# Attention, experts and a dense layer on one core: x of expert tiles 8 to 30 turned by DMA instead of TensorE

## The edit

From tile 8 on x is turned as h is. VectorE splits the words of `x_row` into two planes of 16 bits (`x_halves`, one buffer), a DMA transposes them into `xT_halves` (two buffers), and ScalarE joins the planes into `h_row` and copies them to the PSUM bank that TensorE used to write. VectorE splits x of tile t+3 at the end of its tile t. Tiles 0 to 7 are turned by TensorE as before. The loop of tiles begins one tile later; the ring of gathered rows has 6 places instead of 7, and SyncE stores the tiles up to 24 (before: 23) ahead of the row of tile 5. The order of DMA issues of SyncE is new.

```diff
-RING = 7
+RING = 6
-LOOPED = BY_PE + 2
+LOOPED = BY_PE + 3
+X_BY_PE = LOOPED
...
+            x_halves = x_first[:, F // DM, :].bitcast(U16).rearrange("p (half f) -> p half f", half=2)
+            xT_halves = sb("xT_halves", [P, 2, 2, DM], U16, where=room)
...
 # SyncE
-            for t in range(FIRST + RING, 2 * NT):
+            for t in range(FIRST + RING, 2 * NT + 1):
                 store_tile(t)
...
+            def turn_x_halves(t):
+                sp.wait_ge(x_split, t - X_BY_PE + 1)
+                if t - 2 >= X_BY_PE:
+                    sp.wait_ge(x_joined, 2 * (t - 2 - X_BY_PE) + 1)
+                sp.dma_start_transpose(xT_halves[:, t % 2]..., x_halves...).then_inc(x_halves_turned, 16)
...
+            turn_x_halves(X_BY_PE)
+            load_next_row(X_BY_PE + 2)
+            turn_halves(BY_PE + 2)
+            load_next_row(X_BY_PE + 3)
+            turn_x_halves(X_BY_PE + 1)
+            turn_x_halves(X_BY_PE + 2)
+            for t in range(LOOPED, TILES - 1):
                 turn_halves(t)
+                if t + 4 < TILES:
+                    if t + 4 > 2 * NT:
+                        store_tile(t + 4)
+                    load_next_row(t + 4)
+                if t + 3 < TILES:
+                    turn_x_halves(t + 3)
 # ScalarE
+            def xT_of_halves(t, odd):
+                at = (t - X_BY_PE) * 2
+                act.wait_ge(x_halves_turned, 16 * (t - X_BY_PE + 1))
+                nc.scalar.copy(row_words[:, 0], xT_halves[:, odd]).then_inc(x_joined, 1)
+                act.wait_ge(xT_lo_ready, t)
+                act.wait_ge(x_joined, at + 1)
+                nc.scalar.copy(xT_bank, h_row[:, 0:DM]).then_inc(x_joined, 1)
+                act.wait_ge(h_done, t + 1)
+                act.wait_ge(x_joined, at + 2)
+                nc.scalar.copy(xT_hi[:].rearrange("p c m -> p (c m)"), xT_bank).then_inc(xT_hi_ready, 1)
             def tile(t, odd):
                 halve(t)
-                xT_out(t + 1)
+                if is_later(t + 1, X_BY_PE):
+                    xT_of_halves(t + 1, 1 - odd)
+                else:
+                    xT_out(t + 1)
                 hT_of_halves(t - 1, 1 - odd)
 # VectorE
+            def split_x(t, half, uses):
+                dve.wait_ge(x_row_loaded[half], 16 * uses)
+                if is_later(t, X_BY_PE + 1):
+                    dve.wait_ge(x_halves_turned, 16 * (t - X_BY_PE))
+                nc.vector.tensor_copy(x_halves, x_row[:, half, :].bitcast(U16)...).then_inc(x_split, 1)
...
+            split_x(X_BY_PE, *row_of(X_BY_PE))
+            y_out(BY_PE - 1)
+            tile(BY_PE + 2, BY_PE % 2)
+            split_x(X_BY_PE + 1, *row_of(X_BY_PE + 1))
+            split_x(X_BY_PE + 2, *row_of(X_BY_PE + 2))
+            with dve.Fori(0, (TILES - 3 - LOOPED) // 2) as j:
                 for i in range(2):
                     t = j * 2 + (LOOPED + i)
+                    half, uses = row_of(LOOPED + i + 3)
                     y_out(t - 3)
                     tile(t, (LOOPED + i) % 2)
+                    split_x(t + 3, half, j + uses)
 # TensorE
             def tile(t, odd):
                 older, newer = weights_of(t - 2), weights_of(t)
                 first_of(t, newer)
-                turn_x(t + 1, half, uses)
                 second_of(t - 2, odd, older, free_after=t - 3)
```

More of the change, by code:

```diff
@@ L191, in build @@
             h_halves = sb("h_halves", [P, 2, 2, BANK], U16, where=room)
+            even_hT_halves = sb("even_hT_halves", [P, 2, 2, BANK], U16, where=room)
             y_row = sb("y_row", [P, DM], where=room)
-            even_hT_halves = sb("even_hT_halves", [P, 2, 2, BANK], U16, where=room)
             odd_hT_halves = x_first[:, 0:F // DM, :].rearrange("p r d -> p (r d)").bitcast(U16).rearrange("p (b half f) -> p b half f", b=2, half=2)
             hT_halves_of = [even_hT_halves, odd_hT_halves]
+            x_halves = x_first[:, F // DM, :].bitcast(U16).rearrange("p (half f) -> p half f", half=2)
+            xT_halves = sb("xT_halves", [P, 2, 2, DM], U16, where=room)
         with ExitStack() as room:
@@ L242, in build @@
         h_half_done = sem("h_half_done"); halved = [sem(f"halved{i}") for i in range(2)]; halves_turned = [sem(f"halves_turned{i}") for i in range(2)]; joined = [sem(f"joined{i}") for i in range(2)]
-        h_joined = sem("h_joined"); hT_hi_ready = sem("hT_hi_ready"); hT_lo_ready = sem("hT_lo_ready")
+        h_joined = sem("h_joined"); x_split = sem("x_split"); x_halves_turned = sem("x_halves_turned"); x_joined = sem("x_joined"); hT_hi_ready = sem("hT_hi_ready"); hT_lo_ready = sem("hT_lo_ready")
         y_ready = sem("y_ready"); y_stored = sem("y_stored")
@@ L454, in _, with load_next_row @@
                 load_row(t)
-            for t in range(FIRST + RING, 2 * NT):
+            for t in range(FIRST + RING, 2 * NT + 1):
                 store_tile(t)
[L457 to L462, removed]
-                load_row(t)
-            for t in range(TILES - FIRST, TILES - 1):
-                turn_halves(t)
+            def load_next_row(t):
+                if t - ROWS < X_BY_PE:
+                    sp.wait_ge(x_turned, t - ROWS + 1)
+                else:
+                    sp.wait_ge(x_split, t - ROWS - X_BY_PE + 1)
+                load_row(t)
+            def turn_x_halves(t):
+                sp.wait_ge(x_split, t - X_BY_PE + 1)
+                if t - 2 >= X_BY_PE:
+                    sp.wait_ge(x_joined, 2 * (t - 2 - X_BY_PE) + 1)
+                sp.dma_start_transpose(xT_halves[:, t % 2].rearrange("p a (c m) -> p (a c) m", m=P), x_halves.rearrange("p a f -> p (a f)")).then_inc(x_halves_turned, 16)
+            for t in range(FIRST + ROWS, X_BY_PE):
+                load_next_row(t)
+            turn_halves(BY_PE)
+            load_next_row(X_BY_PE)
+            turn_halves(BY_PE + 1)
+            load_next_row(X_BY_PE + 1)
+            turn_x_halves(X_BY_PE)
[5 more added lines that the diff above has]
+            for t in range(LOOPED, TILES - 1):
+                turn_halves(t)
+                if t + 4 < TILES:
[4 more added lines that the diff above has]
+                    turn_x_halves(t + 3)
             for t in range(TILES - 3, TILES):
@@ L673, in _ @@
                 fetch(source_of(2), c)
-            gather_tiles(FIRST + 2 * RING, 2 * NT)
+            gather_tiles(FIRST + 2 * RING, 2 * NT + 1)
             pool.wait_ge(second_lo, len(SECOND))
@@ L678, in _ @@
             load_weights(source_of(2), 2, source_of(3))
-            gather_tiles(2 * NT, 2 * NT + 3)
+            gather_tiles(2 * NT + 1, 2 * NT + 4)
             load_weights(source_of(3), 3, source_of(4))
-            gather_tiles(2 * NT + 3, TILES)
+            gather_tiles(2 * NT + 4, TILES)
             for e in range(4, E):
@@ L898, in _ @@
             tile(BY_PE + 1, (BY_PE + 1) % 2)
-            with act.Fori(0, (TILES - 2 - LOOPED) // 2) as j:
+            store_row(BY_PE - 1)
+            tile(BY_PE + 2, BY_PE % 2)
+            with act.Fori(0, (TILES - 3 - LOOPED) // 2) as j:
                 for i in range(2):
@@ L903, in _ @@
                     tile(t, (LOOPED + i) % 2)
-            store_row(TILES - 5)
-            tile(TILES - 2, TILES % 2)
+            for t in range(TILES - 3, TILES - 1):
+                store_row(t - 3)
+                tile(t, t % 2)
             store_row(TILES - 4)
@@ L1191, in xT_out, with row_of @@
                 lo_part(xT_lo, xT_bank, xT_hi).then_inc(xT_lo_ready, 1)
+            def split_x(t, half, uses):
+                dve.wait_ge(x_row_loaded[half], 16 * uses)
+                if is_later(t, X_BY_PE + 1):
+                    dve.wait_ge(x_halves_turned, 16 * (t - X_BY_PE))
+                nc.vector.tensor_copy(x_halves, x_row[:, half, :].bitcast(U16).rearrange("p (f half) -> p half f", half=2)).then_inc(x_split, 1)
+            def row_of(t):
+                return (t - FIRST) % ROWS, (t - FIRST) // ROWS + 1
             def tile(t, odd):
@@ L1206, in _ @@
             tile(BY_PE + 1, (BY_PE + 1) % 2)
-            with dve.Fori(0, (TILES - 2 - LOOPED) // 2) as j:
+            split_x(X_BY_PE, *row_of(X_BY_PE))
+            y_out(BY_PE - 1)
+            tile(BY_PE + 2, BY_PE % 2)
+            split_x(X_BY_PE + 1, *row_of(X_BY_PE + 1))
+            split_x(X_BY_PE + 2, *row_of(X_BY_PE + 2))
+            assert (TILES - 3 - LOOPED) % 2 == 0 and ROWS == 2
+            with dve.Fori(0, (TILES - 3 - LOOPED) // 2) as j:
                 for i in range(2):
                     t = j * 2 + (LOOPED + i)
+                    half, uses = row_of(LOOPED + i + 3)
                     y_out(t - 3)
                     tile(t, (LOOPED + i) % 2)
-            y_out(TILES - 5)
-            tile(TILES - 2, TILES % 2)
+                    split_x(t + 3, half, j + uses)
+            for t in range(TILES - 3, TILES - 1):
+                y_out(t - 3)
+                tile(t, t % 2)
             y_out(TILES - 4)
@@ L1609, in first_of, with tile @@
```

(9 more changed lines are left out.)

## The computation

```python
for e in range(E):                                  # E = 8
    for k in range(2):
        mask = top2[:, k] == e
        ...
        h = np.maximum(x[mask] @ w1[e], 0.0)        # 512 -> 1024
        out[mask] += top2_w[mask, k, None] * (h @ w2[e])   # 1024 -> 512
```

## The kernel as it stood

| | |
|---|---|
| time, median of 3 runs | 748.91 us |
| time of the profiled execution | 750.08 us |
| its span in the profile | 748.3 us |
| TensorE busy (matmul) | 731.3 us, 98% |
| ScalarE busy | 330.1 us, 44% |
| VectorE busy | 287.8 us, 38% |
| GpSimd busy | 358.2 us, 48% |
| mean granted clock of TensorE | 0.999 |
| longest wait of TensorE in the expert tiles: for a load of `x_row` | 2.0 us, once |
| share of the DMA engines' time, 205 to 245 us / 245 to 305 us | 0.92 / 0.68 |

### One profiled run, no edit

How to read it: one execution, slowest core, us unless ns; L and a number is a source line. 1 busy time by engine, 2 the same in 40 slices (tenths; PEclk the granted TensorE clock), 3 DMA queues, 4 the chain that set the end, 5 groups by cost and what they waited for, 6 DMA issues and landing times.

```text
span 748.3 us, 13152 instructions
## 1 busy us (share of the span) xinstructions
PE 731.3 (98%) x4307; PEld 596.1 (80%) x4308; DVE 287.8 (38%) x640; ACT 330.1 (44%) x518; POOL 358.2 (48%) x306
## 2 busy tenths in 40 slices
PE   8899999989999999999999999999999999999998
PEld 7677767878888888888788887888888888888886
DVE  5777571213333333333332332464433233332223
ACT  4788752122665565564564655262222222212221
POOL 8598826599999984949859914201120011000000
PEclk9999999999999999999999999999999999999999
DMA  9999746997989874757868734440121000010001
GB/s 185 233 249 254 235 143 213 362 314 190 208 256 234 221 217 133 215 157 196 217 177 227 208 84 132 166 154 14 44 56 58 1 28 28 0 56 0 1 0 57
DMA packets 129080, 110.75 MB, mean 148 GB/s; under 512 B 97800, under 2 KB 101040, under 8 KB 129008
## 3 DMA queue, kind: packets, MB, share of 16 engines
q1 hardware_dynamic: 111008, 58.71, 31.3%
q0 software_dynamic: 12464, 43.79, 19.3%
q10 hardware_dynamic: 5568, 7.72, 2.9%
HBM read 75.24 MB, written 23.59 MB: 132 GB/s over the span
## 4 chain that ended last, share of the span: by engine, by line
PE 88%; DMA 5%; DVE 2%; ACT 2%; issue 1%; POOL 1%; ACTq 0%; SPq 0%; POOLq 0%; DVEq 0%
PE p L1561 39%; PE p L1680 6%; PE p L1682 6%; PE p L1681 6%; PE p L1695 6%; PE p L1697 6%; PE p L1696 6%; DMA x_ring<-x_tokens,token_of 3%; PE p L1361 2%; DMA x_by_tile<-x_ring 2%; PE p L1546 2%; PE p L1381 1%; PE p L1350 1%; PE p L1452 1%; DMA x_row<-x_by_tile 1%
## 5 line engine op out<-in xcount | busy, mean ns | idle before, releaser
L607 POOL TENSOR_TENSOR w_lo<-stage,w_hi 128x1024 fp32r<-128x1024 f32 x56 | 134.9, 2410 | 1.6
L696 POOL DMA_INDIRECT y_pick<-y_by_tile,slots x20 | 19.1, 955 | 167.3 <-PE p L1667 140.0
L1561 PE MATMUL p<-w_hi,xT_hi 128*128 x240 | 94.6, 394 | 0.6 <-DVE xT_lo L1168 0.4
L1561 PE MATMUL p<-w_lo,xT_hi 128*128 x240 | 93.6, 390 | 0.0
L1561 PE MATMUL p<-w_hi,xT_lo 128*128 x240 | 93.5, 389 | 0.0
L924 ACT COPY f_h<-p 128x512 f32<-128x512 f32 x48 | 28.2, 588 | 143.3 <-PE p L1682 143.3
L600 POOL TENSOR_SCALAR w_hi<-stage 128x1024 fp32r<-128x1024 f32 x56 | 59.1, 1056 | 42.9 <-PE p L1561 41.9
L1242 DVE SCALAR_TENSOR_TENSOR f_h<-p,f_h 128x512 f32<-128x512 f32 x48 | 33.1, 691 | 119.9 <-ACT f_h L924 119.9
L1680 PE MATMUL p<-f_xT_hi,w_hi 128*128 (+2 forms) x200 | 77.2, 386 | 0.8 <-DVE f_xT_lo L1234 0.8
L1681 PE MATMUL p<-f_xT_lo,w_hi 128*128 (+2 forms) x200 | 76.2, 381 | 0.0
L1682 PE MATMUL p<-f_xT_hi,w_lo 128*128 (+2 forms) x200 | 76.2, 381 | 0.0
(11 more groups left out here) (248 smaller groups left out, 1457.2 us busy)
## 6 DMA issues: line engine op xcount, KB each, us to landing
stage<-in_moe_w POOLq DMA_DIRECT2D x48, 512.0 KB, 4.8
w_land<-in_moe_w SPq DMA_DIRECT2D x16, 512.0 KB, 6.4
x_by_tile<-x_ring SPq DMA_DIRECT2D x28, 256.0 KB, 5.2
x_row<-x_by_tile SPq DMA_DIRECT2D x28, 256.0 KB, 3.9
y_by_tile<-y_row ACTq DMA_DIRECT2D x28, 256.0 KB, 2.8
x_tokens<-x_out SPq DMA_DIRECT2D x12, 256.0 KB, 6.2
v_win<-in_v SPq DMA_DIRECT2D x6, 384.0 KB, 5.9
out<-f_y SPq DMA_DIRECT2D x9, 256.0 KB, 2.0
```

Of the source, the lines that this page charges most:

```text
L607: pool.tensor_tensor(w_lo[:, par, cols], stage[:, c % STAGES, :], w_hi[:, par, cols].bitcast(F32), ALU.subtract).then_inc(lo_split, 1)
L1561: last = nc.tensor.matmul(bank, a, w, start=(c == 0 and i == 0), stop=(c == left_hi.shape[1] - 1 and i == 2))
```

## Measured

Run time went up by 4.0%.

The changed kernel took 778.65 us (median of 4 runs, 777.37 to 780.21) against 748.68 us for the kernel before (4 runs): ratio 1.0403, 95% interval 1.0378 to 1.0429. It is slower by 30 us, which is above the range of the forecast.

A forecast was written before the change was run, and what follows sets the result against it. The prediction took a ScalarE-VectorE loop of 11.8 us a tile to outlast TensorE's 11.38 us. It summed 748.9 + 9 (loop) + 8 (entry) + 2 (ring, row load) = 768; as terms may overlap, it forecast 766 us, range 753 to 777.

The forecast's parts named there:

- this loop: ScalarE's store of y of tile t-3 waits for VectorE's y copy, that for low parts of hT, those for ScalarE: 11.8 us.
- Its fixed part: ScalarE and VectorE loop: 8.64 us from store to store in the trace, plus 2.03 us for a join and PSUM copy.
- 9 us for the loop: Expert tiles: the loop at 11.8 us exceeds TensorE's 11.38 us, so about 21 tiles pay 0.4 us each.
- the entry into the new way: Splits of tiles 9 and 10 stand ahead of the y copy of tile 5; TensorE stalls some 8 us for y.
- the smaller ring and the later load of the row of tile 5: Smaller ring and one more store ahead of that row load, for which TensorE already waits, add 2 us.
- the price per tile: In the loop of expert tiles, 11.8 us against TensorE's 11.38 us: 0.4 us for each of about 21 tiles.
- The split: On VectorE ahead of the y copy: about 1.15 us, a little under the 1.22 us of the h split reading PSUM.
- The gift of TensorE: Four transposes leave 23 expert tiles; busy 0.60 us a tile, partly overlapped, so at most 13.8 us is gained.

## Review

### Why the forecast had the direction right and the size wrong

The forecast was slower, 766 us within 753 to 777; it was 778.65 us.

**The main cause is the order on VectorE.** The split of x for three tiles ahead, which has time, was put ahead of the copy of y, which has none: ScalarE begins a tile by storing that y, its joins of h come behind, VectorE's low parts of h wait for those, and the next y copy waits for the low parts. With y copied ahead of the split, and all added work kept, the kernel took 758.76 us instead of 778.65. The forecast named this loop and that it would be longer than TensorE's own pace; that held. Its fixed part held too: 8.64 us from store to store, 2.03 us for ScalarE's join and copy and 0.6 us for a short split make 11.2 to 11.3 us, and the tiles with a short split took 11.2. That is still less than the 11.45 us of the kernel before: with a short split the order costs the loop next to nothing, and with y copied first the long splits do not either (11.13 us a tile). The loss in the loop needs both.

**What failed is two sizes, that of the entry and that of the split.** The forecast added 9 us for the loop, 8 for the entry into the new way, and 2 for the smaller ring and the later load of the row of tile 5, to 768 us. In the traces the entry cost 16.3 us, the start, with the row of tile 5, 4.1 us, and all that comes behind the entry 9.8 us: 14.1 in the loop, less 4.3 after it. So it was the entry that carried the time out of the range. That all behind the entry came to nearly the 9 us of the forecast is luck, for the price per tile was wrong.

**The split was priced too low.** The forecast gave it 1.15 us, from a split of h that reads PSUM (1.22 us), and so 11.8 us a tile. The split of x reads and writes SBUF. It takes 0.68 us when GpSimd is not splitting weights and up to 3.90 us when it is, 1.66 us on average, and the loop took 12.23 us a tile. With GpSimd's weight splits cut to 8 columns all 23 splits took 0.68 to 0.69 us and the loop ran at 11.18 us. At 11.8 us the 18 tiles of the loop would have lost 6 us against the 11.45 us of the kernel before; they lost 14. The Trainium skill states such a lock in "SBUF — State Buffer", section "Who interferes with whom": a VectorE copy in a mode that uses both of its SBUF ports and GpSimd share one port pair, and the second to come blocks until the first is done. The trace agrees in part: the copy of 1024 elements is faster than from PSUM when alone (0.68 against 1.22 us), and twelve of the thirteen that took over 1 us, like that from 267.88 to 270.55 us, end while GpSimd issues a DMA between two of its instructions. That the one that came first goes first is not borne out by the start times. With y copied first, five copies began 0.25 to 0.32 us before GpSimd's low part, while GpSimd issued a DMA, and still ended only behind that low part and the high part after it, 4.23 to 4.30 us after their start. One of them (VectorE, then GpSimd):

```profile
304.93 4.23 DVE L1245 COPY x_first<-x_row 128x1024 uint16<-128x1024 uint16 x1
...
304.39 0.76 POOL L590 DMA_DIRECT2D stage<-in_moe_w  x1
305.18 2.40 POOL L636 TENSOR_TENSOR w_lo<-stage,w_hi 128x1024 fp32r<-128x1024 f32 x1
307.55 1.06 POOL L629 TENSOR_SCALAR w_hi<-stage 128x1024 fp32r<-128x1024 f32 x1
308.55 0.72 POOL L590 DMA_DIRECT2D stage<-in_moe_w  x1
```

**The entry was taken at half its size.** The forecast put 8 us on the splits of tiles 9 and 10 ahead of the copy of y of tile 5. The wait for y was 8.9 us, as thought. But TensorE also waited 3.2 us for x of tile 8, whose turn came late too, and then ran at the lower of its clock levels: 12 products 0.43 us apart instead of 0.23 behind the long wait, 8 behind the shorter one, 4 us together. The forecast had neither in its sum. The stretch cost 16.3 us. Moving only the copy of y of tile 5 ahead returned 3 us of the time, for then TensorE waited 4.2 us for x of tile 8 and 2.2 us for x of tile 9. That the entry is dear because the first turns come late, whichever tensor the wait is booked on, is a reading of these waits; an earlier first split, which would show it, was not tried.

**The row of tile 5 was taken at 2 us and cost 4.** TensorE's wait grew from 2.0 to 4.3 us, and 8 products behind it ran at the lower clock, which the forecast had left out. The smaller ring and the extra store alone, in the kernel before, cost 4 to 8 us.

**The gift of TensorE was rightly taken as small.** The forecast capped it at 0.60 us a tile and left it out of its sum. With y copied first, the loop took 11.13 us a tile against 11.45: about 0.3 us a tile returned.

### What to carry to other kernels

Before moving work to an engine that is half idle, follow the loop from one of its instructions back to itself through the other engines and sum it: here VectorE was busy for 38% of the span, and yet an instruction that takes 0.7 us alone, and 1.66 us on average with GpSimd at work beside it, had no room where it was put. What is needed tiles later goes behind what the next tile waits for. Price a new instruction by a row with the same memories on both sides, and ask which other engine works beside it; and give the start of a pipeline its own sum.

### What the runs showed of the hardware that was not expected

- A VectorE copy of 128x1024 16-bit words from SBUF to SBUF took 0.68 us beside an idle GpSimd and up to 4.30 us beside GpSimd's weight splits (2.41 and 1.05 us each). It did not get in between GpSimd's low part and the high part right behind it: it waited through both, and ended behind them, mostly in the 0.7 us in which GpSimd issued a DMA. Where none was issued there (the copies of 3.90 and 4.30 us), GpSimd's next low part took 2.7 us instead of 2.41.
- A wait of 8.9 us cost TensorE more than its length: 12 products at 0.43 us instead of 0.23 behind it, 2.4 us.
- Less work on GpSimd made single DMA turns much later. With its splits cut, weight loads came in bursts, and the slowest turn of h into the even buffer landed 14.1 us after its issue (7.0 in the changed kernel), although the median fell from 4.8 to 3.8 us.
